# Two tiles of expert 0 taken out of the expert loop and computed while the routing runs

### Which function is being tuned?

```python
def _attn_ref(q, k, v):                     # (4, 8, 576, 64)
    ...                                     # q, k averaged over 4 rows: pooled attention, repeated 4 times
    out_local = np.matmul(attn, v)          # and attention in a band |i - j| < 4
    return (out_up + out_local).astype(np.float32)

def _moe_ref(x, w_gate, w1, w2):            # x (2304, 512), 8 experts, 512 -> 1024 -> 512
    logits = x @ w_gate
    expert_idx = np.argmax(logits, axis=1)
    ...
    gate_w = probs[np.arange(N), expert_idx]
    for e in range(E):
        mask = expert_idx == e
        ...
        h = np.maximum(xe @ w1[e], 0.0)
        ye = h @ w2[e]
        out[mask] = gate_w[mask, None] * ye

def _moe2_ref(x, w_in, w_out):              # 512 -> 2048 -> 512
    h = x @ w_in
    ...
    g = np.where(pos, h, np.where(neg, 0.0, (h + beta) ** 2 / (4.0 * beta)))
    return (g @ w_out).astype(np.float32)

def reference(**kwargs):
    attn_out = _attn_ref(**attn_kwargs)
    x = np.ascontiguousarray(attn_out.transpose(0, 2, 1, 3)).reshape(B * S, H * D)
    return _moe2_ref(x=_moe_ref(x=x, **moe_kwargs), **moe2_kwargs)
```

### Which lines change?

The router runs a first time during pairs 13 to 15, for the tokens of batches 0 to 2 and for expert 0 alone. Up to 256 of these tokens are taken out of the routing and form two tiles of their own. They are gathered by two indirect DMAs, turned and split (ScalarE and GpSimd), and go through expert 0 (`early_hidden`, `early_turn_h`, `early_project`) between the steps of the routing. The slots hold the other tokens. The logits of batches 0 to 2 are turned within the loop over batches. The idle transposes are gone. The first 12 of the 16 weight chunks of expert 1 are split by VectorE (`low_near`) and no longer by GpSimd between its gathers. In the last group of the dense layer the products of the last four hidden blocks are put in another order, and SyncE rather than GpSimd waits for the last scatters.

```diff
@@ gpsimd
-        pool.wait_ge(slot_tok_done, 1)
+        pool.wait_ge(early_tok_done, 1)
+        ...
+        for i in range(ES):
+            pool.indirect_dma_start(early_x[i][:], None, x_nat[0:EB * S, :],
+                                    bass.IndirectOffsetOnAxis(ap=early_tok[:, i:i + 1], axis=0)).then_inc(early_loaded[i], 16)
+        pool.wait_ge(first_lo, STG + NCH)
+        pool.sem_inc(lo_done, NCH)
+        for i in range(ES):
+            for half in range(2):
+                ...
+                pool.wait_ge(early_x_hi, 2 * i + half + 1)
+                pool.tensor_tensor(early_xT[i][:, 1, cols], early_raw[i][:, cols], early_xT[i][:, 0, cols],
+                                   ALU.subtract).then_inc(early_xT_done, 1)
+        ...
-        for s in range(NOW):
-            gather_slot(s)
-        ...
-        for n in range(NCH):
-            low_part(1, 1, n)
-            gather_slot(NOW + n)
-        for s in range(NOW + NCH, SLOTS):
-            gather_slot(s)
+        for s in range(SLOTS):
+            ...
+            gather_slot(s)
+        pool.wait_ge(lo_done, NCH + NEAR)
+        for n in range(NEAR, NCH):
+            low_part(1, 1, n)
@@ scalar
+        early_split_x(0)
         for h in range(2):
             take_rows(B - 1, PAIRS - 1, h)
+        early_split_x(1)
         act.wait_ge(shifted_done, 1)
         act.activation(lexp[:], shifted[:], ACT.Exp).then_inc(lexp_done, 1)
+        early_relu_h(0)
+        ...
+        early_relu_h(1)
@@ vector
+            if tail and i == 1:
+                early_first()
+            if tail and i == 2:
+                early_slots()
             for u in range(2):
                 take_local(m, u, local_tr if left >= 2 and i > 0 else tr)
             ...
+            if tail and i == 1:
+                early_rank()
+            if tail and i == 2:
+                early_rows()
+            if tail and i == 3:
+                early_take_tokens()
             for h in range(2):
                 add_pooled(m, h)
         ...
+        def low_near(lo, hi):
+            for n in range(lo, hi):
+                cols = slice(n * CH, (n + 1) * CH)
+                dve.wait_ge(hi_done, NCH + n + 1)
+                dve.tensor_tensor(wts[:, 1, 1, cols], stage[:, n % STG, :], wts[:, 1, 0, cols], ALU.subtract).then_inc(lo_done, 1)
+        ...
         split_x(0)
+        early_take_y(0, early_y_evac)
+        ...
+        low_near(0, NW1)
         relu(0)
+        early_take_y(1, y_evac)
         split_x(1)
         split_h(0)
+        low_near(NW1, NEAR)
@@ tensor
         def turn_rows(m, j, last=False, ahead=False):
             if last:
                 gate_logits(m, j)
             for h in range(2):
+                if last and h == 0:
+                    early_turn_x(0)
+                if last and h == 1:
+                    turn_logits(B - 1)
         ...
-        pe.wait_ge(slot_tok_done, 1)
-        keep_clock(sc[1], SPARE + 4)
-        pe.wait_ge(slots_known, 1)
         ...
+        early_turn_x(1)
+        pe.wait_ge(lo_done, NCH)
+        pe.wait_ge(rows_evac, 2 * N_PAIRS + 2)
+        early_hidden(0)                      # with rank_tokens() in it, behind its third step of four
+        early_turn_h(0)
+        early_hidden(1)
+        token_ids()
+        early_project(0)
+        early_turn_h(1)
         turn_x(0)
-        keep_clock(sc[1], SPARE // 2)
+        pe.wait_ge(slots_known, 1)
+        pe.wait_ge(early_relu, 2 * ES)
         hidden(0, *weights_of(0))
+        early_project(1)
         turn_x(1)
+        pe.wait_ge(early_hT_done, 2 * ES)
         turn_h(0)
-        keep_clock(sc[1], SPARE // 2)
         hidden(1, *weights_of(1))
         ...
-        rows(GROUPS - 1, KFF - 2, (0, 1))
-        rows(GROUPS - 1, KFF - 1, (0,))
-        rows(GROUPS - 1, KFF - 2, (2,))
-        rows(GROUPS - 1, KFF - 1, (1, 2))
+        for f in range(KFF - 4, KFF):
+            rows(GROUPS - 1, f, (0, 1))
+        for f in range(KFF - 4, KFF):
+            rows(GROUPS - 1, f, (2,))
```

More of the change, by code:

```diff
@@ L77 @@
 AT_ENDS = {1: (12,), 2: (13,), 3: (14, 15)}
-AMONG = ()
-NOW = 6
+EB = B - 1
+ET = EB * NT
+ES = 2
+EH = DM // 2
+LEAST = (N - ES * P) // P
+NEAR = 12
 LINE = 0
@@ L215, in write_program @@
     tab_fs = sb("tab_fs", [1, E + 2])
-    assert at[0] <= nc.sbuf_usable_end, at[0]
+    tab_o = sb("tab_o", [1, SLOTS])
+    early0 = sb("early0", [TQ, ET], BF16)
+    early_upto = sb("early_upto", [TQ, ET])
+    early_place = sb("early_place", [TQ, ET])
+    early = sb("early", [TQ, ET], BF16)
+    early_slot = sb("early_slot", [TQ, ES, ET], BF16)
+    early_row = sb("early_row", [TQ, ET], BF16)
+    early_id = sb("early_id", [TQ, 2 * ES, ET], BF16)
+    early_tok96 = sb("early_tok96", [P, ES])
+    early_tok = sb("early_tok", [P, ES], I32)
+    early_n = sb("early_n", [1, 1])
+    assert at[0] <= phase + SLOTS * XW * 4, at[0]
+    at[0] = phase - 2 * NCH * CH * 4
+    early_xT1 = sb("early_xT1", [P, 2, DM], F32R)
+    early_raw1 = sb("early_raw1", [P, DM])
+    assert at[0] <= phase - 2 * NCH * CH * 4 + 4 * 4 * NT * 2 * D
+    at[0] = phase - 2 * NCH * CH * 4 + 4 * (4 * NT * 2 * D + 2 * NB * 2 * D)
+    early_x = [sb(f"early_x{i}", [P, XW]) for i in range(ES)]
+    XE_CHUNK = (4 * NT * 2 * D + 2 * NB * 2 * D) // CH
     at[0] = phase
@@ L323, in write_program @@
     offsets_done = sem("offsets_done")
+    gate_cleared = sem("gate_cleared")
+    early0_done = sem("early0_done")
+    early_ranked = sem("early_ranked")
+    early_step = sem("early_step")
+    early_placed = sem("early_placed")
+    early_at = sem("early_at")
+    early_tokens = sem("early_tokens")
+    early_tok_done = sem("early_tok_done")
+    early_loaded = [sem(f"early_loaded{i}") for i in range(ES)]
+    early_gated = [sem(f"early_gated{i}") for i in range(ES)]
+    early_xT_full = sem("early_xT_full")
+    early_x_hi = sem("early_x_hi")
+    early_xT_done = sem("early_xT_done")
+    early_h_full = sem("early_h_full")
+    early_relu = sem("early_relu")
+    early_hT_full = sem("early_hT_full")
+    early_hT_hi = sem("early_hT_hi")
+    early_hT_done = sem("early_hT_done")
+    early_y_full = sem("early_y_full")
+    early_y_evac = sem("early_y_evac")
+    early_stored = sem("early_stored")
     stage_loaded = [sem(f"stage_loaded{i}") for i in range(STG)]
@@ L403, in _ @@
         load_v(1, 1)
+        with nc.allow_non_contiguous_dma(reason="eight words per token, once"):
+            sp.wait_ge(gate_done, 2)
+            sp.dma_start(x_nat.rearrange("(t p) n -> p t n", p=TQ)[:, :, DM:XW], gate_tok[:]).then_inc(gate_cleared, 16)
         def store_rows(b, j):
@@ L463, in _ @@
         load_group(0)
-        with sp.Fori(12, TILES) as s:
+        with sp.Fori(12, LEAST) as s:
             store_slot(s)
-        with sp.Fori(TILES, SLOTS) as s:
+        with sp.Fori(LEAST, SLOTS) as s:
             with sp.If(s <= end):
@@ L609, in _ @@
         pool.wait_ge(gate_stored, 16)
+        for i in range(ES):
+            pool.wait_ge(early_xT_full, i + 1)
+            pool.indirect_dma_start(early_x[i][:], None, x_nat, bass.IndirectOffsetOnAxis(ap=early_tok[:, i:i + 1], axis=0))\
+                .then_inc(early_gated[i], 16)
+        pool.wait_ge(slot_tok_done, 1)
         def gather_slot(s):
@@ L769, in next_high @@
         def next_high(c, par, e, n):
+            if isinstance(c, int) and c == 1 and n == XE_CHUNK:
+                act.wait_ge(early_stored, 16 * ES)
             if n + AHEAD < NCH:
@@ L821, in _, with early_split_x, early_relu_h @@
             pair(4 * (B - 1) + i, i, 3 - i, B - 1, lambda: last_firsts(i))
+        def early_split_x(i):
+            act.wait_ge(early_xT_full, i + 1)
+            for half in range(2):
+                cols = slice(half * EH, (half + 1) * EH)
+                act.copy(early_raw[i][:, cols], early_xT_ps[i][:, cols])
+                act.copy(early_xT[i][:, 0, cols], early_xT_ps[i][:, cols]).then_inc(early_x_hi, 1)
+        def early_relu_h(i):
+            for half in range(2):
+                act.wait_ge(early_h_full, 2 * i + half + 1)
+                if i > 0 and half == 0:
+                    act.wait_ge(early_hT_done, 2 * i)
+                act.activation(hs[:, half * CH:(half + 1) * CH], h_ps[half][:], ACT.Relu).then_inc(early_relu, 1)
+        early_split_x(0)
         for h in range(2):
             take_rows(B - 1, PAIRS - 1, h)
+        early_split_x(1)
         act.wait_ge(shifted_done, 1)
         act.activation(lexp[:], shifted[:], ACT.Exp).then_inc(lexp_done, 1)
+        early_relu_h(0)
+        for half in range(2):
+            cols = slice(half * CH, (half + 1) * CH)
+            act.wait_ge(early_hT_full, half + 1)
+            act.copy(hT[:, 0, cols], hT_ps[half][:])
+            act.copy(hs[:, cols], hT_ps[half][:]).then_inc(early_hT_hi, 1)
+        early_relu_h(1)
         act.wait_ge(first_hi, NCH)
@@ new lines, in early_rows, with early_take_tokens @@
+        def early_rows():
+            dve.wait_ge(row_numbers_done, 1)
```

(119 more changed lines are left out.)

121 lines of the change are left out of this document (79 added, 42 removed).

### Where does the old version spend its time?

One profiled execution on the slowest core, in us unless ns is written; L12 is line 12 of the kernel. 1 busy time (PEld: TensorE's weight loads), 2 busy tenths in 40 slices (PEclk: granted clock), 3 DMA queues, 4 the chain that ended last, 5 costly groups with the idle time before them and its releaser, 6 DMA issues.

```text
span 844.8 us, 17516 instructions
## 1 busy us (share of the span) xinstructions
PE 809.7 (96%) x5514; PEld 702.7 (83%) x5515; DVE 409.6 (48%) x765; ACT 303.5 (36%) x661; POOL 455.1 (54%) x481
## 2 busy tenths in 40 slices
PE   6999997699999999999999999999999999999995
PEld 5888885578888888888789898989889989898985
DVE  4898997654655465465352332333333333243221
ACT  4677674022433223422233232223223223223221
POOL 6999996398888667866554223114214123213222
PEclk9999998699999999999999999999999999999998
DMA  7889983477775456644440002002002001000000
GB/s 173 222 204 222 226 215 93 109 223 213 211 217 177 141 149 202 197 160 149 127 151 26 1 1 76 1 0 76 1 1 75 0 0 57 18 0 26 12 1 38
DMA packets 108455, 88.51 MB, mean 105 GB/s; under 512 B 66368, under 2 KB 80192, under 8 KB 108416
## 3 DMA queue, kind: packets, MB, share of 16 engines
q10 hardware_dynamic: 23040, 41.95, 16.4%
q1 hardware_dynamic: 81936, 34.67, 15.8%
q0 software_dynamic: 3440, 11.38, 4.0%
HBM read 72.87 MB, written 15.10 MB: 104 GB/s over the span
## 4 chain that ended last, share of the span: by engine, by line
PE 89%; DVE 6%; issue 2%; ACT 1%; POOL 1%; DMA 0%; SPq 0%; DVEq 0%; ACTq 0%; POOLq 0%
PE tp L1395 13%; PE tp L1397 12%; PE tp L1396 12%; PE pt L1397 5%; PE pt L1396 5%; PE pt L1395 5%; PE xo L1395 5%; PE xo L1397 5%; PE xo L1396 5%; PE sc L1396 3%; PE sc L1397 3%; PE sc L1395 3%; PE pt L1439 2%; PE sc L1217 2%; PE xo L1277 1%
## 5 line engine op out<-in xcount | busy, mean ns | idle before, releaser
L647 POOL TENSOR_TENSOR act_s<-act_f,act_s 128x384 fp32r<-128x384 f32 x96 | 97.5, 1019 | 278.8 <-ACT act_s L859 278.7
L524 POOL TENSOR_TENSOR wts<-stage,wts 128x512 fp32r<-128x512 f32 x144 | 185.2, 1307 | 63.7 <-ACT wts L736 62.3
L736 ACT CAST wts<-stage 128x512 fp32r<-128x512 f32 x144 | 88.8, 621 | 195.0 <-DMA stage<-in_moe_w 91.6
L857 ACT ACTIVATE clamped<-clamped,mhalf 128x384 f32<-128x384 f32 x96 | 59.2, 617 | 199.1 <-DVE clamped L1163 199.1
L1395 PE MATMUL tp<-x2T,wts 128*128 128x384 f32 x384 | 130.7, 340 | 0.0
L1397 PE MATMUL tp<-x2T,wts 128*128 128x384 f32 x384 | 128.9, 336 | 0.0
L1396 PE MATMUL tp<-x2T,wts 128*128 128x384 f32 x384 | 128.7, 335 | 0.0
L1163 DVE TENSOR_SCALAR clamped<-tp 128x384 f32<-128x384 f32 x96 | 53.5, 558 | 149.4 <-PE tp L1397 149.4
L1167 DVE SCALAR_TENSOR_TENSOR act_f<-tp,clamped 128x384 f32<-128x384 f32 x96 | 53.5, 557 | 66.3 <-ACT clamped L857 66.3
L1397 PE MATMUL pt<-wts,act_s 128*128 128x512 f32 x192 | 75.3, 392 | 0.0
L1396 PE MATMUL pt<-wts,act_s 128*128 128x512 f32 x192 | 75.1, 391 | 0.0
(11 more groups left out here) (207 smaller groups left out, 1470.2 us busy)
## 6 DMA issues: line engine op xcount, KB each, us to landing
stage<-in_moe_w ACTq DMA_DIRECT2D x128, 256.0 KB, 3.1
y_rows<-xg SPq DMA_DIRECT2D x21, 260.0 KB, 3.3
x<-y_rows SPq DMA_DIRECT2D x6, 780.0 KB, 4.3
qn<-in_q SPq DMA_DIRECT2D x32, 144.0 KB, 4.2
kn<-in_k SPq DMA_DIRECT2D x32, 144.0 KB, 4.4
v<-in_v SPq DMA_DIRECT2D x16, 288.0 KB
x_nat<-xb SPq DMA_DIRECT2D x16, 288.0 KB, 3.7
stage<-in_moe_w_in ACTq DMA_DIRECT2D x16, 256.0 KB, 2.9
```

What stands on the lines that cost most here:

```text
L524: pool.tensor_tensor(wts[:, par, 1, cols], stage[:, n % STG, :], wts[:, par, 0, cols], ALU.subtract).then_inc(lo_done, 1)
L647: pool.tensor_tensor(act_s[f % 4][:, 1, :], act_f[f % 4][:], act_s[f % 4][:, 0, :], ALU.subtract).then_inc(act_lo, 1)
L736: act.copy(wts[:, par, 0, n * CH:(n + 1) * CH], stage[:, n % STG, :]).then_inc(hi_done, 1)
L857: act.activation(clamped[f % 2][:], clamped[f % 2][:], ACT.Square, bias=mhalf[:], scale=0.5).then_inc(square_done, 1)
```

### How fast was the old version?

| what | before |
|---|---|
| time, median of 3 runs | 847.65 us (845.5 to 848.95) |
| the profiled execution: time | 846.69 us |
| the profiled execution: span | 844.8 us |
| TensorE matmul (PE) busy | 809.7 us, 96% of the span |
| TensorE weight loads (PEld) busy | 702.7 us, 83% |
| VectorE (DVE) busy | 409.6 us, 48% |
| GpSimd (POOL) busy | 455.1 us, 54% |
| ScalarE (ACT) busy | 303.5 us, 36% |
| chain that ended last | PE 89%, DVE 6%, issue 2%, ACT 1%, POOL 1% |

### What was predicted before the run?

TensorE was taken to bound the kernel from 173 us on. An early start of 15 us, less short waits, lower clock, ranking and chunk wait, plus the ending, gave 8 us, taken as 9.5: 838 us, 830 to 846.5 8 times in 10.

### Did it help?

Slower: a run takes 1.3% more time than it did.

The changed kernel took 858.24 us (median of 6 runs, 854.79 to 860.25) against 847.65 us before. The ratio is 1.0126, with a 95% interval from 1.0106 to 1.0146. The forecast was 838 us.

A forecast was written before the change was run, and what follows sets the result against it.

The forecast's parts named there:

- Exactly two slots leave the loop, 24.5 us less: Loop over slots: two of 21 slots go, each a hidden-tile turning of 12.27 us, so 24.5 us less there.
- Expert 0 holds four tiles, and batches 0 to 2 very probably fill 256 places: Routing: ScalarE's weights waiting until 204.12 us were read as four expert 0 tiles, so the early tokens number 256.
- The early work starts about 15 us before 165 us: Before the first expert tile at 165.01 us: early tiles start about 15 us sooner, partly in TensorE's idle stretch.
- the last pairs 2 us more: Last pairs before the routing: early ranking adds small operations to VectorE, which sets the pace there; about 2 us lost.
- VectorE's split of expert 1's first chunks may hold TensorE for about 1 us: Before the first slot's relu: VectorE splits eight chunks of expert 1, a new wait costing about 1 us.
- The strongest way to the other side: First slot: chunks still 2.42 us apart hold the relu, TensorE waits some 12 us, pairs lose 3 more; 853 us.
- The ending gains about 1 us: End of the kernel: only one scatter of 0.97 us remains after the last products, gaining about 1 us.
- The sum: Whole kernel: 15 - 3 - 2 - 2 + 1 - 1 = 8 us gained, taken as 9.5 us.
- bound by TensorE: From 173 us on: TensorE sets the time, one turning of a hidden tile following the other in 12.27 us.

### Why was the prediction wrong?

**The main cause.** Expert 1's weights can be asked for only when the routing has named the experts. Before the change three tiles of expert 0 stood between the routing and their first use: first load at 163.07 us, first use in the fourth slot's hidden products at 198.5 us, 35 us later. After it only one tile of expert 0 is left in the loop, and the second slot is the first of expert 1: with the relu put ahead of the weight chunks, the second slot's hidden products waited for chunks of expert 1, 12.2 us in all. In that run the first load was at 181.15 us and the second slot's tokens were split at 197.77 us (197.08 + 0.69), ready for the weights: 17 us. The first eight chunks took 19.5 us to load and split after the change (182.8 to 202.3 us), where they had taken 23.4 before (163.1 to 186.5 us). So the supply did not become slower, but the work that covers it became shorter than the supply. (With the later gathers held back the eight chunks took 15.2 us, which is inside the 17; how much of the loss is theirs stands below.) Two tiles of TensorE's work (24.5 us) were moved ahead of the decision, and they had been the cover of the loads that the decision starts. With the 16 loads of expert 1 left out, the changed kernel took 847.18 us instead of 858.24; the kernel before, with the same left out, took 847.11 us instead of 847.39 (ratio 0.9995, 0.9982 to 1.0009). The loads thus cost 11.1 us after and nothing before, and the change as a whole cost 10.6 us.

GpSimd's eighth and fifteenth splits of expert 1's weights in the kernel before:

```profile
185.17 1.28 POOL L524 TENSOR_TENSOR wts<-stage,wts 128x512 fp32r<-128x512 f32 x1
...
202.19 1.31 POOL L524 TENSOR_TENSOR wts<-stage,wts 128x512 fp32r<-128x512 f32 x1
```

Point by point:

- *Exactly two slots leave the loop, 24.5 us less.* Right: 19 slots instead of 21, and the loop from the second slot's turning to the last slot's split is 22.6 us shorter.
- *Expert 0 holds four tiles, and batches 0 to 2 very probably fill 256 places.* Wrong, and that two slots left is partly luck. The forecast took this from ScalarE's cast at 204.12 us, put down to the fourth hidden product. But the load issued just ahead of that cast also waits for GpSimd's fifteenth split of expert 1's weights, which ended in the same moment (202.19 + 1.31 = 203.50 us). The reference's own inputs (seed 0) give expert 0 357 tokens, three tiles, with 244 of them in batches 0 to 2; the 113 that stay need one tile. So the cover of expert 1's loads was shorter than the forecast could think, before and after.
- *The early work starts about 15 us before 165 us.* Wrong: its first product ran at 160.51 us, 4.5 us before. The forecast gave the last pairs 2 us more and the gather nothing. The last pair's logits came 11.0 us later: 3.42 us of idle time behind VectorE's early operations, and then TensorE at a granted clock of 0.50 for work that before had run mostly at full clock. Another 3.14 us were spent on the gathered rows, which stood behind two weight splits on GpSimd, with the last batch's logits waiting behind them on TensorE. With the idle stretch filled by transposes, TensorE kept its full clock to 143 us and the last logits came at 146.34 us rather than 153.18, so the idle stretch was what took the clock. That alone took 2 us off the median, which is not clear of noise, and the gathers put first took off 6.6 us. The routing's own steps, which the forecast left as they were, took 5.2 us more, 2.9 of them because its ranking product stood behind early products on TensorE. The routing was late, but most of the loss lay behind it.
- *VectorE's split of expert 1's first chunks may hold TensorE for about 1 us.* This is the step that failed most. It took the chunks for a matter of how fast VectorE splits and put 1 us on them; the price of the loads behind them was 11.1 us. VectorE's split is indeed short (0.69 us where GpSimd's took 1.3), but it waited 7.7 us in all for the casts of the first eight, and these mostly for the loads.
- *The strongest way to the other side: eight chunks take 19 us, hold the relu, and the time is 853 us.* The mechanism and the 19 us were right (19.5 us); TensorE's wait behind them was 5.3 us rather than 12. But the pace was not GpSimd's 2.42 us per chunk: the loads took longer. The 25 slot gathers now go out back to back, beside the loads, where before sixteen of them stood each between two splits (the windows are below the list).
- *The ending gains about 1 us.* It gained 2.1 us: from the last copy of rows to the end of the span it took 8.6 us before (836.17 to 844.8) and 6.5 us after (849.51 to 856.0).
- *The sum.* It took TensorE's idle time before the first slot as what the tiles would fill, and then counted TensorE's waits one by one. The trace before showed TensorE busy for 40.30 of 42 us behind the routing, and that was read as "bound by TensorE"; it was so because of the three tiles of expert 0, two of which the change was about to take away. With loads and late routing both taken away (loads left out, gap filled, gathers first) the kernel took 843.26 us, so the idea itself is worth some 4 us once its cover is not needed. That is still 5 us from the forecast of 838.

The stretch of eight chunks in the kernel after, as a window, and the loads' time to landing from 182 to 202 us:

```profile
182.80:202.30 19.50, 13.27 (x66) 10.74 (x64) 10.15 (x17) 5.56 (x9) 14.91 (x16) 0.94 0.98 343
```

```profile
DMA to landing us min/median/max: 4.4/5.1/6.5
```

The kernel before, over its stretch of gathers and loads, and the loads' time to landing from 163 to 200 us:

```profile
163.00:205.00 42.00, 40.30 (x206) 33.48 (x205) 21.72 (x34) 10.46 (x17) 36.51 (x34) 1.00 0.74 229
```

```profile
DMA to landing us min/median/max: 2.5/3.0/5.5
```

In the first stretch the DMA engines are at a share of 0.98 instead of 0.74, and a load takes 5.1 us to land instead of 3.0. The Trainium skill (DMA: Bandwidth & Descriptors, section "Issuing engines are not separate DMA queues") says that DMAs started by ScalarE, SyncE or GpSimd run on the same 16 DMA engines and interleave there; this trace agrees, with 3.0 and 5.1 us. Still, this alone is not shown to be the root: with the later gathers held back the chunks came sooner and TensorE's wait for the first slot's relu fell from 5.3 to 1.0 us, but the kernel took 860.96 us, since GpSimd then had the gathers to do when expert 2's weights were due, and TensorE waited 6.2 us for those. The relu put ahead of the chunks gave 869.15 us, but that order itself stopped the loading (ScalarE stood 13.98 us for VectorE's splits), so it says nothing on the supply. That there is more to deliver behind the routing (25 gathers, then two experts' weights) than the tiles left can cover is argued from these runs and not shown by one.

Open: 2.7 of the 6.6 us by which the earlier gathers lowered the median do not show in the one execution that was profiled. How much of the 11.1 us is the contention and how much the missing cover was not separated further: holding the gathers moved the wait on, leaving out the loads takes away both, and a run with the gathers made cheaper, or set between the splits as before the change, was not tried. And the profiled execution with the loads left out was the slowest of its ten (851.24 us, median 847.18). Against the profiled execution of the changed kernel its span is 6.6 us shorter (849.4 and 856.0 us), and so is the way from the first slot's first product to the second's (13.5 and 20.1 us); the rest of the 11.1 us stands in the medians alone.

### What carries over to other kernels?

Work that a bound engine does behind a decision may be what hides the loads that the same decision starts; before moving such work ahead, compare the time from the first such load to the first use of its data with what is left to cover it (here 35 us shrank to 17, for loads that take 19.5 for the first half alone). When a wait is charged to an engine's order of work, changing the order is a poor test if the new order also stops the supply, as it did here for 13.98 us; leaving the loads out, in the kernel before too, is what named them. And small operations put into the critical engine's stream of another stage cost more than their durations, if the matmul engine's clock falls in the gap that they open.

### What did the runs show of the hardware?

- A two-input operation of VectorE on 96x18 elements took 1.2 to 1.3 us instead of 0.17 when a two-input operation of GpSimd ran beside it, and ended with it within 0.03 us (`early_slot` at 132.19 us and `early` at 133.34 us in the kernel after). A cast of 96x24 elements took 1.22 us instead of 0.17 in the same way (170.50 us; GpSimd's operations ended at 171.68). The Trainium skill (SBUF — State Buffer, section "Who interferes with whom") says that a VectorE instruction with two SBUF inputs contends with a GpSimd instruction that reads SBUF; the trace agrees, with the 1.23 and 1.29 us of the two-input operations.
- After the same gap in pair 14 TensorE's granted clock was not the same in each execution: over 136 to 143 us it was 0.50 in the profiled run of the changed kernel, 0.55 in the one with the relu put first, and 0.78 in the one with the gathers held, none of which touches this stretch. A single profile of the lower clock is thus not the size of its cost in the median, which may be part of why filling the gap moved the logits by 6.8 us in the profile and the median by 2.
- With nothing but the loads of one expert taken away, a clock loss went as well: in the changed kernel TensorE ran at 0.50 from 203 to 210 us, behind its 5.3 us wait, and with the loads left out the clock was 1.00 from 198 to 210 us.
